# Early loads in three or four DMAs each, two chunks per matmul in two levels, and the first w first

### What is the reference?

```python
# r, k, v, w: (4 batches, 8 heads, 768 tokens, 48), float32; u: (8, 48)
for t in range(S):
    cur = np.einsum('bhd,bhe->bhde', u[None] * kt, vt)
    y[:, :, t] = np.einsum('bhd,bhde->bhe', rt, state + cur)
    state = wt[:, :, :, None] * state + np.einsum('bhd,bhe->bhde', kt, vt)
x = y as (4, 768, 384)
u = x + (relu(x^T @ w_tok1) @ w_tok2)^T        # w_tok1 768x256
z = u + relu(u @ w_ch1) @ w_ch2                # w_ch1 384x1536
gate = sigmoid(causal 5-tap convolution of z with conv_w, per channel)
out = (gate * (z @ w_val)) @ w_out             # both 384x384
```

### What was edited?

The early loads (those that ORDER lists; r, k and w of super-unit 0 and 1 are not among them) go out as four DMAs each for r, k and w, and three for v and each chunk of the weights. The products of levels 16 and 32 of super-units 0 to 2 take two chunks in one matmul of 128 stationary and 64 moving columns, so 16 matmuls instead of 64; ScalarE takes the wanted blocks out in 8 and 4 copies instead of 4 and 2. The load of w of super-unit 0 is issued ahead of its r and k; all its joined decays are made at once, and its first `carry` is two half operations. ORDER is a new sequence of the same stages, in which among others c:0 and r:3 stand earlier.

```diff
+PIECES = {"r": 4, "k": 4, "d": 4, "v": 3, "c": 3}
+EARLY = frozenset((name, n) for kind, n, name in PROGRAM if kind == "load")
+def pieces(name, n):
+    return PIECES[name] if (name, n) in EARLY else 1
-BY_SCALAR = {"L16": 4, "L32": 2}
+BY_SCALAR = {"L16": 8, "L32": 4}
...
                 for side in sides:
-                    cols = slice(side * PH * CH, (side + 1) * PH * CH)
-                    sp.dma_start(rk_sides[at][0:RD, cols], rk[b, i][:, cols]).then_inc(rk_in[at], 16)
+                    n = pieces("rk"[side], s)
+                    for piece in range(n):
+                        first = (side * n + piece) * PH * CH // n
+                        cols = slice(first, first + PH * CH // n)
+                        sp.dma_start(rk_sides[at][0:RD, cols], rk[b, i][:, cols])\
+                            .then_inc(first_r_in if (s, side) == (0, 0) else rk_in[at], 16)
...
+            load_w(0)
             load_rk(0)
-            load_w(0)
             sp.dma_start(own_masks[:, :], mask_d).then_inc(mask_in, 16)
             load_rk(1)
             load_w(1)
...
+            def first_joins_and_carry():
+                dve.wait_ge(decay_in[home(0)], 16)
+                for m in JOINS:
+                    join_decays(0, m)
+                ...
+                for n, (side, semaphore) in enumerate(((second, first_r_in), (first, rk_in[landing(0)]))):
+                    ...
+                    dve.wait_ge(semaphore, 16)
+                    if n == 0:
+                        dve.wait_ge(plain_done, 1)
+                    mul(part, part, decay).then_inc(next_done[1], 1)
...
+            def scores_of_two_chunks(s, bank, m):
+                for at0, (two, p2, unit) in enumerate((two, p2, unit) for two in range(2) for p2 in range(2)
+                                                      for unit in range(QS // 2)):
+                    for par in range(2):
+                        rows = slice(par * CH, par * CH + D)
+                        first = ((2 * two + p2) * QS + 2 * unit) * CH
+                        k, r = (x[landing(s)][rows, first:first + 2 * CH] for x in (k_sides, r_sides))
+                        late = r.rearrange("p (n two i) -> p n two i", two=2, i=m)[:, :, 1]
+                        ins = mm(ps[:, bank + par, at0 * CH:(at0 + 1) * CH], k, late, True)
...
+                    if s < SUPERS and name in BY_SCALAR:
+                        scores_of_two_chunks(s, bank, m)
+                        return
```

More of the change, by code:

```diff
@@ L37 @@
 LEVELS = (1, 2, 4, 8, 16, 32)
+JOINS = LEVELS[1:] + (CH,)
 RING, ACC = 0, 2
@@ L58 @@
 ORDER = """
[L59 to L93, removed]
@@ L94 @@
-    gate.3.1.1 M.3.1.1 C1.3.2.5 C2.3.2.4 C2.3.2.5 X.3.2.0 tap.3.2.0 S.3.1.1 O.3.1.0 O.3.1.1 tap.3.2.1 tap.3.2.2
-    V.3.2.0 tap.3.2.3 gate.3.2.0 M.3.2.0 tap.3.2.4 gate.3.2.1 S.3.2.0 M.3.2.1 S.3.2.1 O.3.2.0
+    r:2 F:0 W:0 L2:0 F:1 L1:0 c:0 k:2 r:3 L4:0 F:2 W:1 L8:0 c:1 L2:1 v:0 d:2 w:0 L4:1 c:2 c:3 W:2 L16:0 c:4 L1:1
+    L2:2 c:5 L8:1 i:0 L32:0 L4:2 k:3 L16:1 L8:2 d:3 w:1 T:0 L32:1 w:2 w:3 L16:2 v:1 D:0 L1:2 R:0 T:1 c:6 L32:2 c:7
+    D:1 R:1 F:3 w:4 c:8 c:9 v:2 w:5 A:0 B:0 Z:0 w:6 T:2 w:7 w:8 A:1 B:1 Z:1 r:4 D:2 R:2 c:10 W:3 L1:3 k:4 A:2 w:9
@@ new lines @@
+    P:0 B:2 Z:2 q:0 v:3 L2:3 P:1 L4:3 G1.0.0.0 P:2 G1.0.0.1 L8:3 c:11 c:13 U.0.0.0 L16:3 c:12 c:14 w:10 C1.0.0.0
+    w:11 C1.0.0.1 c:15 w:12 L32:3 c:16 w:13 w:14 w:15 C1.0.0.2 C2.0.0.0 T:3 F:4 C2.0.0.1 W:4 c:17 C1.0.0.3 D:3 L2:4
+    C1.0.0.4 C2.0.0.2 w:16 L4:4 w:17 C2.0.0.3 C1.0.0.5 c:18 w:18 L1:4 c:19 L8:4 C2.0.0.4 C2.0.0.5 X.0.0.0 U.0.1.0
+    w:19 L16:4 tap.0.0.0 tap.0.0.1 A:3 C1.0.1.0 B:3 tap.0.0.2 L32:4 tap.0.0.3 C1.0.1.1 gate.0.0.0 Z:3 C2.0.1.0
+    tap.0.0.4 gate.0.0.1 V.0.0.0 M.0.0.0 M.0.0.1 S.0.0.0 S.0.0.1 C2.0.1.1 C1.0.1.2 F:5 W:5 T:4 O.0.0.0 C2.0.1.2 D:4
@@ new lines @@
+    L2:5 C1.0.1.3 C1.0.1.4 C1.0.1.5 C2.0.1.3 C2.0.1.4 C2.0.1.5 X.0.1.0 tap.0.1.0 L1:5 L4:5 U.0.2.0 L8:5 A:4
+    tap.0.1.1 C1.0.2.0 tap.0.1.2 C1.0.2.1 B:4 L16:5 tap.0.1.3 gate.0.1.0 V.0.1.0 C2.0.2.0 M.0.1.0 tap.0.1.4 Z:4
+    gate.0.1.1 C2.0.2.1 M.0.1.1 S.0.1.0 S.0.1.1 F:6 W:6 L32:5 O.0.1.0 L2:6 C1.0.2.2 T:5 C1.0.2.3 C2.0.2.2 L4:6 D:5
+    C2.0.2.3 C1.0.2.4 L8:6 C2.0.2.4 C1.0.2.5 A:5 C2.0.2.5 X.0.2.0 B:5 Z:5 L1:6 tap.0.2.0 tap.0.2.1 G1.1.0.0
+    tap.0.2.2 tap.0.2.3 G1.1.0.1 V.0.2.0 gate.0.2.0 M.0.2.0 tap.0.2.4 S.0.2.0 gate.0.2.1 M.0.2.1 S.0.2.1 U.1.0.0
@@ new lines @@
+    L16:6 F:7 O.0.2.0 L1:7 L32:6 C1.1.0.0 C1.1.0.1 C1.1.0.2 C1.1.0.3 C2.1.0.0 C2.1.0.1 C2.1.0.2 W:7 T:6 L2:7
+    C1.1.0.4 C1.1.0.5 C2.1.0.3 L4:7 D:6 C2.1.0.4 C2.1.0.5 X.1.0.0 tap.1.0.0 L8:7 U.1.1.0 L16:7 tap.1.0.1 A:6
+    C1.1.1.0 C1.1.1.1 C2.1.1.0 tap.1.0.2 tap.1.0.3 V.1.0.0 gate.1.0.0 tap.1.0.4 M.1.0.0 B:6 S.1.0.0 gate.1.0.1 L32:7
+    C1.1.1.2 Z:6 M.1.0.1 S.1.0.1 F:8 W:8 C2.1.1.1 C2.1.1.2 T:7 C1.1.1.3 C1.1.1.4 L2:8 D:7 C1.1.1.5 C2.1.1.3 C2.1.1.4
+    L1:8 L4:8 O.1.0.0 C2.1.1.5 X.1.1.0 U.1.2.0 tap.1.1.0 L8:8 A:7 tap.1.1.1 C1.1.2.0 tap.1.1.2 C1.1.2.1 C2.1.2.0
@@ new lines @@
+    tap.1.1.3 C1.1.2.2 B:7 Z:7 gate.1.1.0 tap.1.1.4 gate.1.1.1 L16:8 V.1.1.0 M.1.1.0 S.1.1.0 M.1.1.1 S.1.1.1
+    C2.1.2.1 C1.1.2.3 F:9 L32:8 O.1.1.0 W:9 T:8 C2.1.2.2 L2:9 C1.1.2.4 C2.1.2.3 D:8 L4:9 C2.1.2.4 L8:9 L1:9 C1.1.2.5
+    A:8 C2.1.2.5 B:8 X.1.2.0 Z:8 L16:9 tap.1.2.0 tap.1.2.1 G1.2.0.0 tap.1.2.2 tap.1.2.3 G1.2.0.1 gate.1.2.0 V.1.2.0
+    M.1.2.0 tap.1.2.4 gate.1.2.1 M.1.2.1 S.1.2.0 U.2.0.0 S.1.2.1 L32:9 F:10 W:10 O.1.2.0 T:9 C1.2.0.0 C1.2.0.1
+    C1.2.0.2 C1.2.0.3 C2.2.0.0 C2.2.0.1 C2.2.0.2 D:9 L2:10 C2.2.0.3 C1.2.0.4 C1.2.0.5 L1:10 L4:10 C2.2.0.4 C2.2.0.5
@@ new lines @@
+    X.2.0.0 L8:10 U.2.1.0 L16:10 A:9 C1.2.1.0 B:9 L32:10 tap.2.0.0 tap.2.0.1 tap.2.0.2 C2.2.1.0 C1.2.1.1 V.2.0.0
+    gate.2.0.0 M.2.0.0 tap.2.0.3 Z:9 tap.2.0.4 S.2.0.0 C1.2.1.2 C2.2.1.1 C2.2.1.2 gate.2.0.1 M.2.0.1 F:11 T:10
+    C1.2.1.3 C1.2.1.4 C2.2.1.3 D:10 W:11 L2:11 C2.2.1.4 S.2.0.1 C1.2.1.5 L1:11 L4:11 O.2.0.0 C2.2.1.5 X.2.1.0
+    U.2.2.0 tap.2.1.0 L8:11 tap.2.1.1 tap.2.1.2 A:10 C1.2.2.0 L16:11 B:10 Z:10 C1.2.2.1 tap.2.1.3 gate.2.1.0
+    tap.2.1.4 C2.2.2.0 C1.2.2.2 V.2.1.0 C2.2.2.1 gate.2.1.1 M.2.1.0 M.2.1.1 S.2.1.0 S.2.1.1 O.2.1.0 L32:11 C2.2.2.2
@@ new lines @@
+    T:11 C1.2.2.3 D:11 C1.2.2.4 C1.2.2.5 C2.2.2.3 C2.2.2.4 A:11 C2.2.2.5 X.2.2.0 B:11 Z:11 tap.2.2.0 tap.2.2.1
+    tap.2.2.2 G1.3.0.0 tap.2.2.3 G1.3.0.1 V.2.2.0 gate.2.2.0 M.2.2.0 tap.2.2.4 gate.2.2.1 M.2.2.1 U.3.0.0 S.2.2.0
+    C1.3.0.0 C1.3.0.1 C1.3.0.2 S.2.2.1 C1.3.0.3 C2.3.0.0 C2.3.0.1 C2.3.0.2 O.2.2.0 C2.3.0.3 C1.3.0.4 C1.3.0.5
+    U.3.1.0 C2.3.0.4 C2.3.0.5 X.3.0.0 tap.3.0.0 tap.3.0.1 C1.3.1.0 C1.3.1.1 tap.3.0.2 C2.3.1.0 gate.3.0.0 tap.3.0.3
+    C1.3.1.2 V.3.0.0 tap.3.0.4 gate.3.0.1 C2.3.1.1 M.3.0.0 M.3.0.1 C1.3.1.3 C2.3.1.2 C1.3.1.4 C1.3.1.5 C2.3.1.3
@@ L96 @@
+    U.3.2.0 C2.3.1.4 S.3.0.0 S.3.0.1 O.3.0.0 C2.3.1.5 X.3.1.0 C1.3.2.0 C1.3.2.1 tap.3.1.0 C2.3.2.0 tap.3.1.1
+    tap.3.1.2 C1.3.2.2 C1.3.2.3 C2.3.2.1 C1.3.2.4 C2.3.2.2 V.3.1.0 tap.3.1.3 gate.3.1.0 M.3.1.0 tap.3.1.4 gate.3.1.1
+    M.3.1.1 S.3.1.0 S.3.1.1 C2.3.2.3 C1.3.2.5 C2.3.2.4 C2.3.2.5 X.3.2.0 tap.3.2.0 O.3.1.0 O.3.1.1 V.3.2.0 tap.3.2.1
+    tap.3.2.2 gate.3.2.0 tap.3.2.3 M.3.2.0 tap.3.2.4 S.3.2.0 gate.3.2.1 M.3.2.1 S.3.2.1 O.3.2.0
 """
@@ L323, in decays @@
             return wp_sides[home(s)][0:RD, W_AT[m]:W_AT[m] + PH * CH // m]
+        first_r_in = sem("first_r_in")
         rk_in = [sem(f"rk_in{i}") for i in range(4)]
@@ L381, in states_until, with loaded, chunk_pieces, decays_loaded @@
             return STATES * (s // SUPERS - 1) + QS * (s % SUPERS) + q + PAIRS * STATES
+        def loaded(s):
+            there = [x for x in range(s + 1) if landing(x) == landing(s)]
+            return 16 * sum(pieces("r", x) * (x > 0) + pieces("k", x) for x in there)
+        def chunk_pieces(n):
+            k = chunks[n][3].shape[1]
+            return k if k > 1 else PIECES["c"]
+        def decays_loaded(s):
+            return 16 * sum(pieces("d", x) for x in range(s + 1) if home(x) == home(s))
+        def values_loaded(s):
+            return 16 * sum(pieces("v", x) for x in range(s % 2, s + 1, 2))
+        def carried(s, m):
+            return next_done[m], s + (2 if m == 1 else 1)
         def chunks_of(s):
@@ L412, in load_rk @@
                 for side in sides:
-                    cols = slice(side * PH * CH, (side + 1) * PH * CH)
-                    sp.dma_start(rk_sides[at][0:RD, cols], rk[b, i][:, cols]).then_inc(rk_in[at], 16)
+                    n = pieces("rk"[side], s)
[4 more added lines that the diff above has]
+                            .then_inc(first_r_in if (s, side) == (0, 0) else rk_in[at], 16)
             def load_w(s):
                 b, i = divmod(s, SUPERS)
-                need(sp, next_done[1], tenant(s))
+                need(sp, next_done[1], tenant(s) and tenant(s) + 1)
                 need(sp, decay_done[2], tenant(s))
-                sp.dma_start(w_sides[home(s)][0:RD, :], w[b, i]).then_inc(decay_in[home(s)], 16)
+                n = pieces("d", s)
+                for piece in range(n):
```

(72 more changed lines are left out.)

### What does the profiler show before the change?

How to read it: one execution, slowest core, us unless ns; L and a number is a source line. 1 busy time by engine, 2 the same in 40 slices (tenths; PEclk the granted TensorE clock), 3 DMA queues, 4 the chain that set the end, 5 groups by cost and what they waited for, 6 DMA issues and landing times.

```text
span 614.2 us, 22746 instructions
## 1 busy us (share of the span) xinstructions
PE 588.3 (96%) x10444; PEld 573.5 (93%) x10444; DVE 397.7 (65%) x672; ACT 217.9 (35%) x407; POOL 39.4 (6%) x67
## 2 busy tenths in 40 slices
PE   3778999999999999999999999999999999999997
PEld 3768989999999999999999999999999999999997
DVE  6977998695675684485666683576774281362266
ACT  4329526245224341234226142323333241131233
POOL 0000001102100200200300200300300200000000
PEclk9999999999999999999999999999999999999999
DMA  8633563022031121003104020103000000000001
GB/s 245 204 113 112 147 197 105 15 89 58 2 88 58 30 61 58 2 3 94 52 15 127 8 87 28 33 3 88 2 30 27 2 1 27 2 1 1 27 2 51
DMA packets 14864, 35.19 MB, mean 57 GB/s; under 512 B 1776, under 2 KB 8176, under 8 KB 14768
## 3 DMA queue, kind: packets, MB, share of 16 engines
q1 hardware_dynamic: 11184, 29.01, 16.3%
q10 hardware_dynamic: 3584, 4.72, 2.2%
HBM read 29.01 MB, written 4.72 MB: 55 GB/s over the span
## 4 chain that ended last, share of the span: by engine, by line
PE 89%; DVE 6%; issue 3%; ACT 1%; DMA 1%; SPq 0%; DVEq 0%; ACTq 0%
PE ps L873 89%; DVE rk L664 1%; DMA w<-in_w_dram 1%; DVE at L721 1%; DVE gate_last L836 1%; DVE st L738 1%; DVE rk_next L664 1%; ACT rk L513 0%; DVE ch L670 0%; DVE wp L664 0%; DVE at_next L721 0%; DVE xs L761 0%; ACT fk L513 0%; DVE x_last L779 0%; ACT ch L513 0%
## 5 line engine op out<-in xcount | busy, mean ns | idle before, releaser
L873 PE MATMUL ps<-hid,ch 128*128 128x256 f32 x1296 | 163.2, 282 | 0.0
L873 PEld LDWEIGHTS ps<-hid,ch 128*128 128x128 f32 x1296 | 156.6, 188 | 0.7
L873 PE MATMUL ps<-us,ch 128*128 128x256 f32 x1188 | 149.4, 282 | 0.5 <-ACT us L513 0.5
L873 PEld LDWEIGHTS ps<-us,ch 128*128 128x128 f32 x1188 | 142.8, 188 | 1.8 <-DVE us L795 0.7
L773 DVE SCALAR_TENSOR_TENSOR hid<-ps,hid 128x512 fp32r<-128x512 f32 x72 | 49.6, 690 | 128.5 <-ACT hid L608 128.5
L608 ACT ACTIVATE hid<-ps 128x512 fp32r<-128x512 f32 x72 | 43.0, 599 | 181.3 <-PE ps L873 181.1
L873 PE MATMUL ps<-rk 48*64 48x32 f32 (+1 forms) x2240 | 47.8, 243 | 17.8 <-DVE rk L664 12.5
L873 PEld LDWEIGHTS ps<-rk 48*64 48x64 f32 (+1 forms) x2240 | 44.2, 162 | 21.6 <-issue 19.6
L836 DVE SCALAR_TENSOR_TENSOR gate<-xf,cw,gate 128x256 f32<-128x256 f32 x132 | 57.1, 480 | 2.2 <-ACT gate L587 1.2
L664 DVE TENSOR_TENSOR rk<-rk,wp 112x1024 f32<-112x1024 f32 x35 | 43.0, 1228 | 7.4 <-PE ps L873 7.4
L664 DVE TENSOR_TENSOR rk_next<-rk_next,wp 112x1024 f32<-112x1024 f32 x25 | 30.5, 1219 | 13.9 <-PE ps L873 13.9
(11 more groups left out here) (94 smaller groups left out, 642.9 us busy)
## 6 DMA issues: line engine op xcount, KB each, us to landing
rk<-in_rk_dram SPq DMA_DIRECT2D x14, 448.0 KB, 5.0
w<-in_w_dram SPq DMA_DIRECT2D x12, 448.0 KB, 3.9
vs<-in_v_dram SPq DMA_DIRECT2D x12, 384.0 KB, 6.1
raw_ch<-in_moe_w_ch_dram SPq DMA_DIRECT2D x12, 384.0 KB, 3.9
rk_next<-in_rk_dram SPq DMA_DIRECT2D x10, 448.0 KB, 5.4
out_dram<-gate ACTq DMA_DIRECT2D x22, 192.0 KB, 1.9
raw_tok<-in_moe_w_tok_dram SPq DMA_DIRECT2D x4, 384.0 KB, 3.9
raw_val<-in_moe_w_val_dram SPq DMA_DIRECT2D x1, 384.0 KB, 3.1
```

What stands on the lines that cost most here:

```text
L873: return nc.tensor.matmul(out, lhsT, rhs, start=start, stop=stop, skip_group_check=True, **kw)
```

### How long did it take before?

| | before |
|---|---|
| median (lowest to highest) | 617.61 us (615.33 to 618.57) |
| the profiled execution, its span | 616.01 us, 614.2 us |
| PE busy | 588.3 us (96%) |
| DVE busy | 397.7 us (65%) |
| ACT busy | 217.9 us (35%) |
| granted TensorE clock | 1.00 |
| moved over all DMA queues | 35.19 MB |

### What happened to the run time?

New time over old: 1.0159, so slower.

| | before | after |
|---|---|---|
| median (lowest to highest), six executions each | 616.47 us (613.68 to 618.62) | 625.88 us (625.08 to 628.20) |
| the profiled execution, its span | 616.01 us, 614.2 us | 628.20 us, 626.4 us |
| PE busy | 588.3 us | 601.8 us |
| span less PE busy | 25.9 us | 24.6 us |
| first products of TensorE | 9.33 us | 12.84 us |

The ratio is 1.0159, with a 95% interval from 1.0127 to 1.0190: the change makes the kernel 1.6% slower. The profiled execution is the longest of the six, so its 12.2 us of extra span exceed the 9.4 us between the medians. From the first `tok,h` matmuls to the end both take the same, 530.9 us and 530.3 us; all of the loss lies ahead of them.

A forecast was written before the change was run, and what follows sets the result against it. Nearly all the span is unchanged TensorE work; the change acts on the first 80 us, bound by a chain alternating between TensorE and VectorE. 617.6 - 3 (pauses) - 1.5 (merged stages) gave about 613 us, forecast 613.0, between 607.5 and 618.5.

The forecast's parts named there:

- The size of a merged stage: Levels 16 and 32: 16 half-row matmuls take 1.0 to 1.75 us; 2.5 us over six stages, perhaps 1.5 let through by VectorE.
- The pauses: First 80 us: four TensorE pauses, 5.3 us, read as instruction-fetch waits; smaller DMAs and fewer instructions save 3 us.
- nothing net: Chain start: early decays take 0.8 us of VectorE work out, but first products start perhaps 0.9 us later.
- The strongest way to the other side: Early loads: saturated DMA engines move 1 KB rows slower, VectorE's chain stretches, about 620 us; slower by over 0.5%: chance 0.11.

### Why was the prediction wrong?

The forecast was 613.0 us between 607.5 and 618.5; the kernel took 625.9 us, ratio 1.0159. Here are the parts one on top of the other, by the ratios to the kernel before, times 616 us:

| step | ratio after it | worth |
|---|---|---|
| DMA pieces alone | 0.9975 | -1.5 us |
| and the new sequence | 1.0049 | +4.6 us |
| and the first w ahead, with its decays joined early | 1.0080 | +1.9 us |
| and the merged products (the whole change) | 1.0159 | +4.9 us |

The merged products are the main cause of the slowdown: they alone, in the old kernel, gave 1.0120 (1.0076 to 1.0164), or 7.4 us, and taking them back out of the changed kernel gave 4.9 us. The new sequence comes next, with 4.6 us in the one place where it was measured; the part of the first w is as small as the uncertainty of the two ratios that it stands between. TensorE's clock is no rival for the merged products: among the executions whose mean granted clock reads 0.991 or 0.992, the changed kernel took 625.1 to 627.7 us and the same kernel with single-chunk products 620.3 to 623.3 us.

**The size of a merged stage: the step that failed most.** The prediction took 1.0 to 1.75 us for a stage of 16 two-chunk matmuls, from a 112-row transpose at 0.22 us, halved since the new matmuls "use half the rows each", and counted 2.5 us saved over six stages. A merged stage took 3.68 us, where a level-16 stage had taken 1.93 us and a level-32 stage 1.08 to 1.47 us: six merged stages take 21.8 us, about 12 us more. The halving is what failed: using half the rows buys nothing. Without it the prediction's own 0.22 us gives 16 times 0.22, or 3.5 us, close to what was measured. A second reading was wrong too, though the price did not rest on it: the 64 records of an old stage are 32 matmuls, traced twice each, so that merging halves their number only. With 64 records at 30 ns and 32 merged ones at 115 ns, the time does not go by the number of matmuls. Halving the moving side left the stage at 3.62 us. So the moving side does not set the rate, which leaves the load of the stationary side. An old stage loads 64 columns 64 times, each load in the other column half and the other row half of the array than the last; a merged one loads 128 columns 32 times, each across both column halves. That the column halves load side by side is what fits these numbers and was not isolated. Level 32 lost most, since its stages had loaded only 32 columns a time.

The Trainium skill, in "TensorE: Matmul & The Clock Gate", section "LDWEIGHTS (loading the stationary operand)", says that a load's time goes by its columns and not by the rows it fills, and gives columns divided by 1.2 in ns. By that rule a 128-column load is an estimated 107 ns; the trace has 115 ns a record, and 113 ns with half the moving columns, so here the rule and the trace agree. For a 64-column load the rule gives an estimated 53 ns, and the trace has a record every 30 ns, so for those the rule holds only if two loads overlap.

**Why 12 us of extra TensorE time cost 5 to 7 us.** With single-chunk products in the changed kernel TensorE stood 4.9 us in pauses without a named cause, with the merged ones 0.5 us: in these two traces the longer stages took the place of 4.4 us of idle time. In the old kernel they did so less, with pauses of 5.3 us before and 4.1 us with the merged products alone; there TensorE's waits for VectorE fell as well, from 14.6 to 12.3 us, and stages behind 66 us were shorter, as the clock rose earlier. How the rest of the 12 us divides was not isolated.

**The pauses.** The prediction read them as TensorE's instruction fetches and counted 3 us from small DMAs and fewer instructions. The reading was right: in the kernel before each of the four pauses ends 1.3 to 1.6 us behind the end of a transfer of about 16 KB on the instruction queue, and over the traces of eight kernels this holds for 22 of 28 pauses. The price was too high, and the reason given for it is not borne out. With small DMAs alone the pauses fell from 5.3 to 1.5 us in the trace, and the time by 1.5 us; but the instruction transfers ahead of the pauses took no less than before (1.0 to 1.9 us against 0.9 to 1.2). Nor did small DMAs keep the pauses short: in four other kernels with small DMAs and single-chunk products they were 4.9, 1.6, 1.9 and, with one stage moved, 4.7 us. In each of these four one pause of 1.14 us stands 2.9 to 3.5 us behind the last instruction transfer and is something else. Why the pauses differ so between kernels stays open.

**The new sequence: left out of the sum.** The prediction had no term for it. It cost about 4.6 us with single-chunk products and the first w in its old place. The sequence moves the first token products behind the outputs of super-unit 2, so that TensorE comes to those outputs before VectorE has made the states, and waits 2.0 us (2.2 us in the changed kernel). With that one stage moved back the wait is gone and the ratio fell from 1.0049 to 1.0014, about 2.2 of the 4.6 us; the intervals touch, so this is likely and not settled. What costs the rest was not isolated. Part of it lies ahead of that stage: counted from the first products, the new sequence reaches the last matmuls in front of the state outputs 1.1 us later than the old one (57.20 against 56.08 us).

**The first w ahead: "nothing net" was nearly so, but its parts were not.** The prediction had the first products 0.9 us later; they came 3.5 us later, at 12.84 us. Of this 1.28 us is ScalarE's table load. It used to run at 1.19 us, beside the loads; with a second wait ahead of the first copy it runs behind that wait, in the chain. With a single wait it went back to 1.19 us, and the first products came at 11.82 us instead of 12.94. The rest is mostly r and k, which now land last, at 8.8 us, where the chain had waited for w until 7.8 us, and the copy of 1.1 us that follows them and had been hidden beside the load of w. The time lost was about 1.9 us by the ratios, with intervals that overlap.

**The strongest way to the other side** that it named, slower DMAs by 1 KB rows, was not it: with the small DMAs alone the kernel was faster (ratio 0.9975), though from 5 to 10 us they moved 278 GB/s against 297 and the start was 0.64 us later.

### What carries over to other kernels?

Before merging small matmuls into fewer large ones, count matmuls in the code against records in the trace, and do not take a matmul for cheaper because it uses fewer rows: here a record with 128 stationary columns cost nearly four times one with 64 (115 against 30 ns). A pause inside a run of matmuls can be held against the transfers of the instruction queue before it is given a cause. An extra wait ahead of an engine's first instruction can move what stood before it, here a table load, from the shadow of the loads into the chain. And when a change brings a new sequence with it, read where each engine will arrive before its input: one filler stage that moved behind its gap cost about 2 us, as near as the intervals tell, as much as the DMAs gave.

### What did the runs show of the hardware?

Matmul records with 128 stationary columns and 48 rows, in alternate row halves, followed each other at 115 ns with 64 moving columns and at 113 ns with 32; with 64 stationary columns, in alternate row and column halves, they followed at 30 ns, and with 32 at 17 ns. All of these are at the lower of the clock's two levels: the 64-column stage that took 1.93 us there took 1.14 us behind 74 us in the kernel before.

Pauses of TensorE of 0.2 to 2.8 us inside a run of matmuls end 1.3 to 1.6 us behind the end of a transfer of about 16 KB on the instruction queue: 4 of 4 in the kernel before, 3 of 3 with small DMAs alone, and the one of the changed kernel.

TensorE's granted clock reads 1.00 in the profile's first 70 us, but the durations there are those of the lower level. The same 12 matmuls of 384 columns took 2.35 us in the kernel before and 3.92 us in the changed one, both at a column that reads 1.00; in the kernel with the merged products alone they took 4.08 us where the column reads 0.50, the lower of the two levels, 1.2 GHz:

```profile
72.00:74.00 2.00, 0.59 (x28) 0.59 (x32) 2.00 (x3) 1.57 (x3) 0.00 (x0) 0.77 0.46 85
74.00:76.00 2.00, 2.00 (x85) 2.00 (x77) 1.63 (x6) 1.38 (x2) 0.00 (x0) 0.50 0.46 156
76.00:78.00 2.00, 2.00 (x12) 1.89 (x7) 2.00 (x11) 0.00 (x0) 0.00 (x0) 0.50 0.35 63
```

Ahead of that fall TensorE had stood still for 2.42 us, up to 73.41 us. In that trace the stages had become shorter once before, near 66 us (32 records in 0.73 us after 1.07 us); in the kernel before they do near 70 us, in the changed one only behind 83 us. In the profiled run of the changed kernel this costs about 1.6 us in the 12 matmuls and 0.8 us in the two groups ahead of them (1.11 and 1.10 us against 0.68 and 0.68 at the upper level). It varies from one execution to the next and was not held fixed in any run.
